# Prefix products of a gated attention scan, run as two chains from the middle of each chunk

**Profile.** How to read it: one execution, slowest core, us unless ns; L and a number is a source line. 1 busy time by engine, 2 the same in 40 slices (tenths; PEclk the granted TensorE clock), 3 DMA queues, 4 the chain that set the end, 5 groups by cost and what they waited for, 6 DMA issues and landing times.

```text
span 1005.3 us, 15151 instructions
## 1 busy us (share of the span) xinstructions
PE 814.9 (81%) x5092; PEld 733.6 (73%) x5092; DVE 641.0 (64%) x1106; ACT 477.9 (48%) x780; POOL 87.0 (9%) x121
## 2 busy tenths in 40 slices
PE   2445350498988888499999869999999999999998
PEld 1222220387878787489999859999989999999997
DVE  5888888898999885768778645443343433433433
ACT  8575754676777653546556423333233333333221
POOL 3000000300000001224334320000000000000000
PEclk9665555699999999589999969999999999999999
DMA  8710101577777877756776430010010100000000
GB/s 253 225 17 12 18 12 18 144 211 220 229 241 218 237 211 263 267 196 229 254 256 216 167 118 1 1 63 1 0 63 0 60 2 0 32 1 1 32 1 32
DMA packets 84785, 113.68 MB, mean 113 GB/s; under 512 B 34784, under 2 KB 57568, under 8 KB 84352
## 3 DMA queue, kind: packets, MB, share of 16 engines
q1 hardware_dynamic: 81280, 102.43, 33.4%
q0 software_dynamic: 3456, 10.62, 3.2%
HBM read 73.56 MB, written 17.69 MB: 91 GB/s over the span
## 4 chain that ended last, share of the span: by engine, by line
PE 74%; DVE 11%; issue 7%; DMA 4%; SPq 2%; DVEq 1%; ACT 1%; POOL 0%; ACTq 0%; POOLq 0%
PE psD L1623 8%; PE psD L1622 8%; PE psD L1624 8%; DVE tv L1075 5%; PE psT L1622 5%; PE psT L1623 5%; PE psT L1624 5%; PE psS L1622 5%; PE psS L1623 5%; PE psS L1624 4%; PE psS L1535 4%; PE psD L1499 3%; DMA A<-in_decay 3%; DVE A L1077 2%; PE psY L1523 2%
## 5 line engine op out<-in xcount | busy, mean ns | idle before, releaser
L1437 DVE TENSOR_TENSOR r<-rl 128x512 f32<-128x512 f32 x96 | 66.5, 693 | 159.3 <-ACT rl L1034 159.3
L1034 ACT ACTIVATE rl<-psD 128x512 f32<-128x512 f32 x96 | 57.4, 598 | 200.1 <-PE psD L1624 199.1
L1622 PE MATMUL psD<-xlT_hi,wi_hi 128*128 128x512 f32 x288 | 115.6, 401 | 2.7 <-DMA xl<-final 2.7
L1623 PE MATMUL psD<-xlT_lo,wi_hi 128*128 128x512 f32 x288 | 114.4, 397 | 0.0
L1624 PE MATMUL psD<-xlT_hi,wi_lo 128*128 128x512 f32 x288 | 113.6, 394 | 0.0
L1164 DVE TENSOR_TENSOR h_lo<-r,h_hi 128x512 fp32r<-128x512 f32 x96 | 66.4, 692 | 66.0 <-ACT h_hi L1037 66.0
L1037 ACT CAST h_hi<-r 128x512 fp32r<-128x512 f32 x96 | 59.6, 621 | 72.8 <-DVE r L1437 72.8
L1535 PE MATMUL psS<-Qt,Kt 128*128 128x128 f32 x384 | 52.0, 292 | 23.4 <-issue 23.2
L1467 PE MATMUL psT<-sq,ident 128*128 128x512 f32 (+1 forms) x56 | 31.7, 746 | 47.0 <-ACT sq L798 47.0
L1535 PEld LDWEIGHTS psS<-Qt,Kt 128*128 128x128 f32 x384 | 47.9, 203 | 28.1 <-issue 28.1
L1623 PE MATMUL psT<-wo_lo,h_hi 128*128 128x384 f32 x192 | 64.8, 338 | 0.0
(11 more groups left out here) (218 smaller groups left out, 1999.3 us busy)
## 6 DMA issues: line engine op xcount, KB each, us to landing
w1r<-in_moe_w SPq DMA_DIRECT2D x9, 1536.0 KB, 6.8
w2r<-in_moe_w SPq DMA_DIRECT2D x8, 1536.0 KB, 8.3
A<-in_decay SPq DMA_DIRECT2D x16, 576.0 KB, 4.7
Kt<-Ku SPq DMA_DIRECT2D x88, 96.0 KB, 2.6
Qt<-Qu SPq DMA_DIRECT2D x88, 96.0 KB, 2.7
ks<-in_k SPq DMA_DIRECT2D x24, 256.0 KB, 3.2
qs<-in_q SPq DMA_DIRECT2D x24, 256.0 KB, 3.1
vs<-in_v SPq DMA_DIRECT2D x24, 256.0 KB, 3.1
```

The costliest lines, as they stand in the source:

```text
L1034: nc.scalar.activation(rl[:, :], bank[4 + n % 2], ACT.Relu).then_inc(s_rl, 1)
L1437: dve.tensor_tensor(r2[:, n % 2, :], rl[:, :], rl[:, :], ALU.mult).then_inc(s_r2, 1)
L1622: pe.matmul(out, left[0], right[0], start=first, stop=False)
L1623: pe.matmul(out, left[0], right[1], start=False, stop=False)
```

**Old kernel.**

- time, median of 3 runs: 1007.01 us (1002.37 to 1009.78)
- profiled execution, its own time: 1007.06 us
- its span: 1005.3 us
- busy: PE / DVE / ACT / POOL: 81% / 64% / 48% / 9% of the span
- granted TensorE clock, 20 to 100 us and 100 to 170 us: 0.59 and 0.50 of full speed
- granted TensorE clock, 215 to 440 us: 0.91
- last sum of the scan starts: 176.41 us
- mask of chunk 0 starts: 195.51 us

**Computes.**

```python
mag = np.sqrt(a_re * a_re + a_im * a_im)
scale = np.minimum(mag, 0.999) / (mag + 1e-06)
a_re_n, a_im_n = (a_re * scale, a_im * scale)
for t in range(S):
    ar, ai = (a_re_n[:, :, t, :, None], a_im_n[:, :, t, :, None])
    new_re = ar * S_re - ai * S_im
    new_im = ar * S_im + ai * S_re
    kv = np.einsum('bhd,bhe->bhde', k[:, :, t], v[:, :, t])
    S_re, S_im = (new_re + kv, new_im)
    y[:, :, t] = np.einsum('bhd,bhde->bhe', q[:, :, t], S_re)
```

**Modification.** Each chunk of 128 positions gets two chains of products, one from its middle to its end and one from its middle backwards. A step therefore has four operations, product of the first half, product of the second half, sum of the first half, sum of the second half, and there are 64 steps in 16 blocks of 4. The first half is stored in reversed order. For positions before the middle, queries and keys change roles: one is divided by the products, the other multiplied ("over" and "under"). Both go into one tile, QKu, which has two buffers, and one set of four transfers per chunk stacks them into QKt, where there were four for the queries and four for the keys. ScalarE's order within a block, the block ahead whose squares it takes, the copies of the prefix into A2 and the copy of the output (two operations instead of one) follow.

```diff
-TB = 8
-NBLK = C // TB
+L = C // 2
+TB = 4
+NBLK = L // TB
...
-            Ku = alloc(two, "Ku", [P, 2, W])
-            Qu = alloc(two, "Qu", [P, 2, W])
-            Kt = alloc(two, "Kt", [P, 2, 2, PAIRS, C])
-            Qt = alloc(two, "Qt", [P, 2, 2, PAIRS, C])
+            QKu = alloc(two, "QKu", [P, 2, 2, 2 * PAIRS, 2, L])
+            QKt = alloc(two, "QKt", [P, 2, 2, PAIRS, 4, L])
...
+        chain = A[:, 0:2 * L + 2].rearrange("p (h r) s c -> p h r s c", h=2)
...
-            def stack_q(i):
+            def stack(i):
                 u = i % 2
-                sp.wait_ge(s_qu, i + 1)
+                sp.wait_ge(s_uu, i + 1)
+                sp.wait_ge(s_ou, i + 1)
                 if i >= 2:
+                    sp.wait_ge(s_tr, updates(i - 2))
                     sp.wait_ge(s_sc, i - 1)
                     if carries(i - 2):
                         sp.wait_ge(s_cr, carries(i - 2))
                 for h in range(2):
                     for s in range(2):
...
+                        sp.dma_start(QKt[lanes(s, i), u, h].rearrange("p c b t -> p (c b t)"),
+                                     QKu[lanes(h, i), u, s].rearrange("p a x t -> p (a x t)")).then_inc(s_qk[u], 16)
...
             def block_(b, u, more):
-                if not (known(b) and b == 0):
-                    sines(b, u)
                 if more >= 1:
                     root(b + 2, u)
+                sines(b + 1, 1 - u)
+                if more >= 1:
                     factor(b + 2, u)
                 if more >= 2:
-                    square(b + 3, 1 - u)
+                    square(b + 4, u)
...
-                    act.copy(xT[:, :, :], psY[:, :, :]).then_inc(s_xT, 1)
+                    act.copy(xT[:, :, 0:L], psY[:, :, 0:L][:, :, ::-1])
+                    act.copy(xT[:, :, L:C], psY[:, :, L:C]).then_inc(s_xT, 1)
...
                 else:
                     dve.wait_ge(s_rr, b + 1)
-                    dve.tensor_tensor(X[:, u, :, :, 0, :], decays(b), bc(nrm[:, u].rearrange("p (t c) -> p t c", t=TB), 2, 2),
-                                      ALU.mult).then_inc(s_im, 1)
+                    for h in range(2):
+                        to = X[:, u, :, 0:6:5, :] if h == 0 else X[:, u, :, 2:7:4, :]
+                        last = dve.tensor_tensor(to, decays(b)[:, h], bc(nrm[:, u, h].rearrange("p (t c) -> p t c", t=TB), 2, 2),
+                                                 ALU.mult)
+                    last.then_inc(s_im, 1)
 
             def step(t, u, j, first):
 
-                pre = A[:, bass.ds(t, 1), 0:2, :].rearrange("p o s c -> p (o s) c")
-                dst = A[:, bass.ds(t + 1, 1), 0:2, :].rearrange("p o s c -> p (o s) c")
-                if not first:
-                    dve.wait_ge(s_pv, 2 * t)
-                dve.tensor_tensor(tv[:, :, :, :], bc(pre, 1, 2), X[:, u, j], ALU.mult).then_inc(s_pv, 1)
-                dve.wait_ge(s_pv, 2 * t + 1)
-                dve.tensor_tensor(dst, tv[:, 0], tv[:, 1, ::-1], ALU.add).then_inc(s_pv, 1)
+                pre, dst = chain[:, :, bass.ds(t, 1)], chain[:, :, bass.ds(t + 1, 1)]
+                for h in range(2):
+                    if not first:
+                        dve.wait_ge(s_pv, 4 * t - 1 + h)
+                    dve.tensor_tensor(tv[:, :, h].rearrange("p w s c -> p w (s c)"),
+                                      bc(pre[:, h].rearrange("p o s c -> p (o s c)"), 1, 2),
+                                      X[:, u, j].rearrange("p (w h s) c -> p w h (s c)", w=2, h=2)[:, :, h], ALU.mult
+                                      ).then_inc(s_pv, 1)
+                for h in range(2):
+                    dve.wait_ge(s_pv, 4 * t + 1 + h)
+                    dve.tensor_tensor(dst[:, h].rearrange("p o s c -> p (o s) c"), tv[:, 0, h], tv[:, 1, h, ::-1], ALU.add
+                                      ).then_inc(s_pv, 1)
...
-            def keys(i):
+            def scaled(i, x, kind, done):
+                u = i % 2
+                if i >= 2:
+                    dve.wait_ge(s_qk[u], 64 * (i // 2))
+                dve.tensor_tensor(QKu[:, u, :, :, kind, :], Pc[:, i % 3].rearrange("p s (a t) -> p s a t", t=L),
+                                  bc(x.rearrange("p (a t) -> p a t", t=L), 1, 2), ALU.mult).then_inc(done, 1)
...
                 def turn_waits(i):
-                    pe.wait_ge(s_kr[i % 2], 64 * (i // 2 + 1))
+                    pe.wait_ge(s_qk[i % 2], 64 * (i // 2 + 1))
```

More of the change, by code:

```diff
@@ L27 @@
 TINY = 1e-18
-TB = 8
-NBLK = C // TB
+L = C // 2
+TB = 4
+NBLK = L // TB
+SB = 8
+SBLK = C // SB
 LEAST = 2.0 ** -60
@@ L33 @@
 DT = DC // PAIRS
-PRE = C - 2 * TB
-BLK = 2 * TB * DC
-WIDE = 2 * TB * COLS
+PRE = L - 2 * TB
+HB = TB * DC
+BLK = 4 * HB
+SPREAD = 8
+WIDE = 2 * SB * COLS
 BP = B * PAIRS
@@ L64, in bc, with build @@
     return a.to_broadcast(shape)
-def build(nc, decay, wide, q, k, v, w_skip, w_gate, w1, w2, w_in, w_out, y):
+def build(nc, decay, wide, over, under, v, q, k, v_seq, w_skip, w_gate, w1, w2, w_in, w_out, y):
     ctx = ExitStack()
@@ L103, in build @@
         with one:
[L104 to L112, removed]
+            sq = alloc(one, "sq", [P, 2, 2, 2 * HB])
+            y0 = alloc(one, "y0", [P, 2, 2, HB])
+            ysq = alloc(one, "ysq", [P, 2, 2, HB])
+            fac = alloc(one, "fac", [P, 2, 2, HB])
+            nrm = alloc(one, "nrm", [P, 2, 2, HB])
+            mags = alloc(one, "mags", [P, 2, 2, HB])
+            X = alloc(one, "X", [P, 2, TB, 8, DC])
+            tv = alloc(one, "tv", [P, 2, 2, 2, DC])
+            esq = alloc(one, "esq", [P, 2, 2, DC])
             zrow = alloc(one, "zrow", [P, SUB, DM])
@@ L120, in build @@
             kin = alloc(two, "kin", [P, W])
-            Ku = alloc(two, "Ku", [P, 2, W])
-            Qu = alloc(two, "Qu", [P, 2, W])
-            Kt = alloc(two, "Kt", [P, 2, 2, PAIRS, C])
-            Qt = alloc(two, "Qt", [P, 2, 2, PAIRS, C])
+            QKu = alloc(two, "QKu", [P, 2, 2, 2 * PAIRS, 2, L])
+            QKt = alloc(two, "QKt", [P, 2, 2, PAIRS, 4, L])
+            em = alloc(two, "em", [P, 2, 2, DC])
+            eb = alloc(two, "eb", [P, 2, DC])
             KT = alloc(two, "KT", [P, 2 * PAIRS, P])
@@ L130, in build @@
             parts = alloc(two, "parts", [P, NT, PAIRS, NG])
-            qs = alloc(two, "qs", [P, 2, W])
-            ks = alloc(two, "ks", [P, 2, W])
+            uns = alloc(two, "uns", [P, 2, W])
+            ovs = alloc(two, "ovs", [P, 2, W])
             vs = alloc(two, "vs", [P, VB, PAIRS, 2, HALF])
@@ L143, in build @@
         with slow:
[L144 to L150, removed]
+            zraw = alloc(slow, "zraw", [P, 2, SB * COLS])
+            zsq = alloc(slow, "zsq", [P, 2, SB * COLS])
+            zm = alloc(slow, "zm", [P, SB * COLS])
+            zy = alloc(slow, "zy", [P, SB * COLS])
+            zyq = alloc(slow, "zyq", [P, SB * COLS])
+            zq = alloc(slow, "zq", [P, B, PAIRS, SB])
+            zk = alloc(slow, "zk", [P, B, PAIRS, SB])
             zv = alloc(slow, "zv", [P, BP, D])
@@ L233, in build @@
                 psY[:, :, :].rearrange("p a b -> p (a b)"), psX[:, :]]
-        squares = [psT[:, :, :].rearrange("p a b -> p (a b)"), psS[:, :, :, :].rearrange("p h c t -> p (h c t)")]
+        sums = [psT[:, :, :].rearrange("p (h a) b -> p h (a b)", h=2), psS[:, :, :, :].rearrange("p h c t -> p h (c t)")]
+        sums = [x[:, :, 0:HB] for x in sums]
+        chain = A[:, 0:2 * L + 2].rearrange("p (h r) s c -> p h r s c", h=2)
         psDv = psD[:, :, :, 0:D]
@@ L275, in build @@
         s_zg = sem("s_zg")
-        s_q = [sem(f"s_q{u}") for u in range(2)]
-        s_k = [sem(f"s_k{u}") for u in range(2)]
+        s_un = [sem(f"s_un{u}") for u in range(2)]
+        s_ov = [sem(f"s_ov{u}") for u in range(2)]
         s_v = [sem(f"s_v{u}") for u in range(VB)]
@@ L287, in build @@
         s_kin = sem("s_kin")
[L288 to L291, removed]
+        s_ou = sem("s_ou")
+        s_uu = sem("s_uu")
+        s_em = sem("s_em")
+        s_qk = [sem(f"s_qk{u}") for u in range(2)]
         s_tr = sem("s_tr")
@@ L317, in pview, with keys_of, queries_of, halves_of @@
         def pview(i, t0=0, t1=C):
-            if i < DT:
-                return A[:, t0 + 1:t1 + 1, 0:2, i * PAIRS:(i + 1) * PAIRS].rearrange("p t s c -> p s c t")
-            return A2[:, t0:t1, 0:2, (i - DT) * PAIRS:(i - DT + 1) * PAIRS].rearrange("p t s c -> p s c t")
+            x, n = (A, i) if i < DT else (A2, i - DT)
+            x = x[:, :].rearrange("p (h r) s c -> p h r s c", h=2)
+            return x[:, :, t0:t1, 0:2, n * PAIRS:(n + 1) * PAIRS].rearrange("p h t s c -> p s c h t")
+        def keys_of(u, h, c):
+            return QKt[:, u, h, c, 1:3, :].rearrange("p b t -> p (b t)")
+        def queries_of(u, h, c):
+            return QKt[:, u, h, c, 0::3, :]
+        def halves_of(x):
+            return x.rearrange("p (b t) -> p b t", b=2)
         s_rc = sem("s_rc")
@@ L428, in over_blocks @@
             with eng.Fori(0, NC) as c:
```

(151 more changed lines are left out.)

116 lines of the change are left out of this document (51 added, 65 removed).

**Forecast.** VectorE was taken to bound the scan, each product and sum waiting for the other. About 32 us of waits saved, counted as 27, all on the path, with the chunk stage even, gave 980 us, range 965 to 996.

**After the run.** Change in run time: +1.0%.

With the change the kernel takes 1015.74 us against 1006.07 us before in the same runs (medians of 12 each). The ratio is 1.0103, with a 95% interval from 1.0082 to 1.0124: about 1% slower. The two profiled executions have spans of 1005.3 us before and 1013.5 us after, and the difference of 8.2 us falls apart into a gain and two losses.

| stretch | before | after | difference |
|---|---|---|---|
| start to the end of the scan's last sum | 176.7 us | 143.6 us | -33.1 us |
| from there to the mask of chunk 0 | 18.8 us | 23.3 us | +4.5 us |
| mask of chunk 0 to mask of chunk 23 | 197.0 us | 233.8 us | +36.8 us |
| from there to the end | 612.8 us | 612.8 us | 0.0 us |

A forecast was written before the change was run, and what follows sets the result against it.

The forecast's parts named there:

- The scan: Scan of decay products: two independent chains cover each other's waits on VectorE, about 32 us over 16 blocks, 27 counted.
- half-step of the scan: One product and one sum on VectorE in the scan's loop: about 0.60 us instead of 0.95.
- cut to 27 for register work in the loop: Scan loop: register work may keep part of the waits, so 27 us counted instead of about 32.
- ScalarE fits: Scan: ScalarE, busy 6.3 us a block, still fits into a block of 8 us, though closely.
- The chunk stage: After the scan: waits removed against larger joint transfers that the transposes need, taken as even within some 6 us.
- the wait for the queries that goes: Chunk stage: the scores wait 2.50 us before the change; set against the larger joint transfer.
- The prediction's own way to slower: Joint transfer 2 us later for each of 24 chunks, register work eating most overlap: about 1020 us; slower-by-over-1% chance 0.04.

**Why the prediction was wrong.**

**The main cause of the outcome.** The change makes the scan 33.1 us shorter and loses 41.3 us right behind it. The loss comes from stacking keys and queries in one set of four transfers of 192 KB: the transposes of the keys, which used to wait for four of 96 KB, now wait for all of it: 6.74 us from the first issue in a typical turn, where it was 4.39 with separate transfers. The lost time shows on TensorE as longer waits, 46.5 us in all where there were 26.6, and as a lower granted clock, 0.90 where it was 0.98, at which as many instructions took 187.4 us for 170.8. The wait stands in each of three loops from chunk to chunk that the timelines show: through the carried-state products, which stand behind the transposes and free the buffer for the next transfer; through ScalarE, whose copy of the transposed keys stands ahead of the squares that VectorE's next sum needs; and through the scores, which stand behind the transposes too. Two runs show it from both sides. With the joint transfer put into the kernel before, and the scan left as it was, the time rose from 1004.54 to 1047.46 us. With the two chains kept and keys and queries stacked by separate transfers again, and the keys' transfer still waiting for the carried-state products, it was 980.08 us, a ratio of 0.9766 to the kernel before where the change has 1.0103: some 34 us. (VectorE wrote the tile with twice as many operations in that run, 1.8 us more busy time in the stage. SyncE's order of issues was that of the changed kernel in both runs, so it is not the cause by itself either.)

**The scan: right, and better than counted.** The prediction had a half-step of the scan, one product and one sum, falling from 0.95 to 0.60 us, since each chain's wait is filled with the other's operation. Measured are 0.60 in the loop. A block, of which the scan has 16, was to take 8 us; it takes 8.09 (the products for X start at 100.44 and again at 108.53). The sum came to 32 us and was cut to 27 for register work in the loop; measured are 33.1, so the cut was not needed. The number of operations and their sizes are the same as before: only the wait for the operation in front was removed, 0.23 us behind a product (0.60 from start to start, less the 0.37 of operations that do not depend) and 0.12 behind a sum (0.35 less 0.23).

The Trainium skill, "VectorE: DVE Perf Modes", section "The DRAIN you can't avoid", found that semaphores between successive copies cost nothing extra, and its rules advise fewer operations, not fewer semaphores. That was measured on copies; this trace differs for an operation that needs the result of the one in front: with as many operations, the scan is 33.1 us shorter once another chain's operation stands between the two.

**ScalarE fits: right.** It was to have 6.3 us of work in a block of 8 us. VectorE is busy 35.00 of 35 us in the loop, so it does not wait for ScalarE.

**The chunk stage: the step that failed.** The prediction said of the joint transfer "I take this as even, within some 6 us". It named both sides, the wait for the queries that goes and the joint transfer twice as large that the transposes need, gave no sum for either, and did not follow the second around its loops. The stage, from the first to the last time that VectorE masks a chunk's scores, took 36.8 us more, and the stretch before it 4.5 us more. The term that was set to nothing was larger than the gain: the joint transfer stands in three loops, and the stage had little slack to take it up, with 8.6 us for a chunk (197.0 us for 23) and TensorE busy for 170.8 of the 197.0 us. A transfer that is 2.35 us longer (6.74 less 4.39), 22 times, would be 52 us if each chunk paid it whole and 26 if every second did; the 36.8 us lie between the two. That is an estimate that leaves the lower clock out. The prediction's own way to slower had the direction and the place right: a joint transfer 2 us later for each of 24 chunks. It also wanted the overlap of the scan to fail, which was not needed, and its terms do not add up to its 1020 us: 24 times 2 us are 48, and with most of the 27 us gone as well that is over 1040. With separate transfers the kernel took the 980 us that were forecast for the joint one, and that is partly luck: the scan gave 6 us more than the 27 counted, and some 6 us were lost behind it.

**Which loop holds it: not one.** With the carried-state products moved ahead of the transposes, so that the transfer no longer waited for them, the kernel took 1005.11 us, about 10 less than with the whole change. With the copy of the keys on ScalarE moved as well it took 1003.98. The wait only moved: VectorE's sum no longer waited for ScalarE's squares (in all 36.8 us of waiting before that step), and the mask waited 30.9 us for the scores in place of 5.0. With keys and queries stacked by separate transfers, and the orders as in the changed kernel, the wait for the carried products could stay and the time was 980.08 us. So the order is not the cause by itself; what the transposes wait for is, and the order decides through which loop it is paid. That the loop through the scores holds it at last was read from a timeline (one turn of 20.3 us for two chunks) and not tried by a run.

**The 4.5 us before the first mask.** Part of it is the same transfer: 7.3 us from its first issue (152.63) to the first transposes (159.93), where the keys of the kernel before took 4.7 (183.86 to 188.57). The rest is that the issue itself came 1.8 us after the tile was written (150.84), since SyncE was still busy with the last copies of the prefix and two loads; before, it came at once. These are read from the two timelines. In the two runs with separate transfers this stretch took 21.2 and 20.8 us, where the changed kernel has 23.3 and the kernel before 18.8, so about half of the 4.5 us goes with the joint transfer.

**What stays open.** Whether the joint transfer is longer for its bytes or for the length of its rows was not tried, nor separate transfers with the transposes waiting for both, which would tell the size of a transfer from the wait for the half that is not needed. With separate transfers the stage still took 4 us more than in the kernel before (201.0 us for 197.0); no run shows why, nor what orders of their own would gain.

**What to carry to other kernels.**

When two chains of dependent short operations can be interleaved on one engine, the gain can be read from the trace before: the start-to-start time of dependent operations less that of independent ones, times the number of steps. When transfers are merged, follow every reader: the earliest reader now waits for the last byte, the buffer comes free with the last reader, and if that closes a loop the longer transfer is paid in each turn. When one cut of a loop gives back less than expected, look for the next loop that holds the same transfer, and shorten the transfer rather than cut again.

**What the runs showed of the hardware.**

Merging two transfers into one of twice the bytes did not save issue time in proportion: four issues of 96 KB take about 2.4 us of SyncE's queue, eight of them about 5.0, four of 192 KB 3.1 to 3.3 us, and the median landing rises from 2.4 to 2.7 us up to 3.7. The Trainium skill, "DMA: Bandwidth & Descriptors", section "Rules for kernel authors", advises for many small transfers to "Coalesce into one large transfer" and names 64 KB as the size under which overhead is most of the cost. The transfers of 96 KB lay above that, and here the coalesced one cost some 34 us because something waited for half of it.

In this stage TensorE's waits were paid twice. The granted clock of the stage fell from 0.98 to 0.90, and with as many instructions its busy time rose from 170.8 to 187.4 us. The eight transposes after a wait of 4.90 us at 180.04 us took 1.97 us in the changed kernel, and 1.09 after one of 2.18 at 264.29; the carried products took 1.98 and 1.09 in the same places. The granted clock was 0.50 from 180 to 184 us and 1.00 from 264.2 to 267 us, the two levels of 1.2 and 2.4 GHz, and the engine had been idle before it fell.
